# Eight staging buffers for expert weights, with all high halves on ScalarE and the low halves split between VectorE and GpSimd

## What was changed

There are eight staging buffers, one for each chunk of an expert. All eight high halves are made by ScalarE: in the first slot of an expert two ahead of each of the two relus and four after the token copy. VectorE makes the low halves of chunks 0 to 3 at the start of its slot and of chunk 4 at the end, GpSimd those of chunks 5 to 7. A load waits only for the low half of the same chunk of the previous expert.

```diff
--- before.py
+++ after.py
@@ -47,13 +47,14 @@
     NOWHERE = 4.0 * N
     SLOTS = N // P + E
     CH = DC + FC // 2
-    STAGE = 4
+    LOWV = 5
+    LOWP = CH - LOWV
     YR = 4
     SCALE = float(D) ** -0.5
     NMASK = 3
     SK = H * NS
     assert D * 2 == P and H * D == DM and F == 2 * DM and DM == 512 and NQ % 2 == 0
-    assert 3 * SK <= P and SK == 32 and NT >= 4 and CH == 2 * DC and STAGE == DC
+    assert 3 * SK <= P and SK == 32 and NT >= 4 and CH == 2 * DC and DC < LOWV < CH
 
     routed = nc.dram_tensor("routed", (E * REGION, ROW), F32, kind="Internal").ap()
 
@@ -141,7 +142,7 @@
         WL = [None, None]
         WH[0] = sb(two, "WH0", [P, CH, F], F32R)
         WL[0] = sb(two, "WL0", [P, CH, F], F32R)
-        est = [sb(two, f"est{i}", [P, F], F32) for i in range(STAGE)]
+        est = [sb(two, f"est{i}", [P, F], F32) for i in range(CH)]
         assert nc.sbuf_base <= attn_end
         WH[1] = sb(two, "WH1", [P, CH, F], F32R)
         WL[1] = sb(two, "WL1", [P, CH, F], F32R)
@@ -224,10 +225,9 @@
         counts_done = sem("counts_done")
         route_step = sem("route_step")
         route_done = sem("route_done")
-        est_in = [sem(f"est_in{i}") for i in range(STAGE)]
+        est_in = [sem(f"est_in{i}") for i in range(CH)]
         ew_high = sem("ew_high")
         ew_lowv = sem("ew_lowv")
-        ew_highp = sem("ew_highp")
         ew_lowp = sem("ew_lowp")
         xs_in = sem("xs_in")
         xs_T = sem("xs_T")
@@ -357,18 +357,18 @@
             def load_expert(e):
                 for c in range(CH):
 
-                    if c >= DC:
-                        sp.wait_ge(ew_lowv, DC * e + (c - DC + 1))
+                    if not isinstance(e, int) and c < LOWV:
+                        sp.wait_ge(ew_lowv, LOWV * e + (c + 1 - LOWV))
                     elif not isinstance(e, int):
-                        sp.wait_ge(ew_lowp, DC * e + (c - DC + 1))
+                        sp.wait_ge(ew_lowp, LOWP * e + (c + 1 - CH))
                     if c < DC:
                         src = w1[bass.ds(e, 1), P * c:P * c + P, :].rearrange("e p f -> (e p) f")
-                        dst = est[c % STAGE][:, :]
+                        dst = est[c][:, :]
                     else:
                         k = c - DC
                         src = w2[bass.ds(e, 1), 2 * P * k:2 * P * k + 2 * P, :].rearrange("e (j p) n -> (e p) j n", p=P)
-                        dst = est[c % STAGE][:, :].rearrange("p (j n) -> p j n", j=2)
-                    sp.dma_start(dst, src).then_inc(est_in[c % STAGE], 16)
+                        dst = est[c][:, :].rearrange("p (j n) -> p j n", j=2)
+                    sp.dma_start(dst, src).then_inc(est_in[c], 16)
 
             load_expert(0)
 
@@ -532,21 +532,17 @@
                 iteration(t, t % 2, None, True, True, True, (t + 3) % NQ if t + 3 < NT else None)
             iteration(NT - 2, 0, None, True, True, True)
 
-            def split_expert(e, par, chunks):
+            def expert_low(e, par, chunks):
 
                 for c in chunks:
-                    pool.wait_ge(est_in[c % STAGE], 16 * ((CH // STAGE) * e + c // STAGE + 1))
-                    stand(pool)
-                    pool.tensor_scalar(WH[par][:, c, :], est[c % STAGE][:, :], 1.0, 1.0, ALU.mult, ALU.mult).then_inc(ew_highp, 1)
-                    pool.wait_ge(ew_highp, DC * e + (c - DC + 1))
-                    pool.tensor_tensor(WL[par][:, c, :], est[c % STAGE][:, :], WH[par][:, c, :], ALU.subtract).then_inc(ew_lowp, 1)
+                    pool.wait_ge(ew_high, CH * e + (c + 1))
+                    pool.tensor_tensor(WL[par][:, c, :], est[c][:, :], WH[par][:, c, :], ALU.subtract).then_inc(ew_lowp, 1)
 
             iteration(NT - 1, 1, None, False, True, True)
-            split_expert(0, 0, range(DC, CH - 2))
             send_row(NT - 2, 0)
-            split_expert(0, 0, range(CH - 2, CH - 1))
+            expert_low(0, 0, range(LOWV, CH - 1))
             send_row(NT - 1, 1)
-            split_expert(0, 0, range(CH - 1, CH))
+            expert_low(0, 0, range(CH - 1, CH))
             pool.sem_inc(y_free, YR - 1)
 
             def send_tiles(e, base):
@@ -572,13 +568,13 @@
             pool.wait_ge(counts_done, 1)
             with pool.register("tiles_before") as base:
                 pool.reg_mov(base, 0)
-                split_expert(1, 1, range(DC, CH))
+                expert_low(1, 1, range(LOWV, CH))
                 send_tiles(0, base)
                 with pool.Fori(1, E // 2) as w:
 
-                    split_expert(pool.snap(2 * w), 0, range(DC, CH))
+                    expert_low(pool.snap(2 * w), 0, range(LOWV, CH))
                     send_tiles(pool.snap(2 * w - 1), base)
-                    split_expert(pool.snap(2 * w + 1), 1, range(DC, CH))
+                    expert_low(pool.snap(2 * w + 1), 1, range(LOWV, CH))
                     send_tiles(pool.snap(2 * w), base)
                 send_tiles(E - 1, base)
                 pool.wait_ge(y_sent, 16 * pool.snap(base))
@@ -685,7 +681,7 @@
             def expert_high(e, par, chunks):
 
                 for c in chunks:
-                    act.wait_ge(est_in[c], 16 * ((CH // STAGE) * e + 1))
+                    act.wait_ge(est_in[c], 16 * e + 16)
                     act.copy(WH[par][:, c, :], est[c][:, :]).then_inc(ew_high, 1)
 
             def iteration(t, par, i, att, moe, row, ahead=None):
@@ -756,6 +752,8 @@
                     move_x(t + 1)
                 if moe:
                     move_lT(t, 1)
+                if last:
+                    expert_high(0, 0, range(DC, CH))
             split_k_high(0, 0, 0)
             split_q_high(0, 0)
             act.wait_ge(dve_const, 7)
@@ -808,6 +806,10 @@
                 with act.Fori(0, tiles) as n:
                     s = act.snap(act.snap(base) + n)
                     for j in range(2):
+                        if split:
+
+                            with act.If(n == 0):
+                                expert_high(act.snap(e + 1), 1 - par, range(2 * j, 2 * j + 2))
                         act.wait_ge(eh_done, 2 * s + (j + 2))
 
                         act.wait_ge(h_T, 2 * s + 1)
@@ -824,7 +826,7 @@
                     if split:
 
                         with act.If(n == 0):
-                            expert_high(act.snap(e + 1), 1 - par, range(DC))
+                            expert_high(act.snap(e + 1), 1 - par, range(DC, CH))
                     act.wait_ge(y_done, s + 2)
 
                     act.wait_ge(y_free, s + 1)
@@ -1013,7 +1015,7 @@
             def expert_low(e, par, chunks):
 
                 for c in chunks:
-                    dve.wait_ge(ew_high, DC * e + (c + 1))
+                    dve.wait_ge(ew_high, CH * e + (c + 1))
                     dve.tensor_tensor(WL[par][:, c, :], est[c][:, :], WH[par][:, c, :], ALU.subtract).then_inc(ew_lowv, 1)
 
             def iteration(t, par, i, att, moe, row, before):
@@ -1105,6 +1107,7 @@
             iteration(NT - 2, 0, None, True, True, True, True)
             iteration(NT - 1, 1, None, False, True, True, True)
             iteration(NT, 0, None, False, False, True, True)
+            expert_low(0, 0, range(DC, LOWV))
             choose(NT - 1)
             weigh(NT - 1, 1)
             position(NT - 1, 1)
@@ -1175,6 +1178,9 @@
                 tiles = dve.value_load(route[0:1, bass.ds(e, 1)], min_val=1, max_val=N // P)
                 with dve.Fori(0, tiles) as n:
                     s = dve.snap(dve.snap(base) + n)
+                    if split:
+                        with dve.If(n == 0):
+                            expert_low(dve.snap(e + 1), 1 - par, range(DC))
                     meta(s + 1, False)
                     for j in range(2):
                         dve.wait_ge(hT_high, 2 * s + (j + 2))
@@ -1182,7 +1188,7 @@
                     x2_lower(s + 1)
                     if split:
                         with dve.If(n == 0):
-                            expert_low(dve.snap(e + 1), 1 - par, range(DC))
+                            expert_low(dve.snap(e + 1), 1 - par, range(DC, LOWV))
                 dve.reg_mov(base, dve.snap(dve.snap(base) + tiles))
 
             with dve.register("tiles_before") as base:
@@ -1414,7 +1420,7 @@
 
             def expert_tile(s, e, par):
 
-                pe.wait_ge(ew_lowv, DC * e + DC)
+                pe.wait_ge(ew_lowv, LOWV * e + DC)
                 pe.wait_ge(x2_high, s + 1)
                 pe.wait_ge(x2_low, s + 1)
                 pe.wait_ge(relu, 2 * s + 1)
@@ -1435,7 +1441,8 @@
                         op = pe.transpose(S[j][:, P * c:P * c + P], hbuf[:, P * f:P * f + P], ident[:, :])
                     op.then_inc(h_T, 1)
 
-                pe.wait_ge(ew_lowp, DC * e + DC)
+                pe.wait_ge(ew_lowv, LOWV * e + LOWV)
+                pe.wait_ge(ew_lowp, LOWP * e + LOWP)
                 pe.wait_ge(y_row, s + 1)
                 for j in range(2):
                     pe.wait_ge(hT_high, 2 * s + (j + 2))
```

## The computation

```python
def _moe2_ref(x, w_gate, w1, w2):          # x 3072x512, w1 8x512x1024, w2 8x1024x512
    logits = x @ w_gate
    expert_idx = np.argmax(logits, axis=1)
    logits_shift = logits - logits.max(-1, keepdims=True)
    probs = np.exp(logits_shift)
    probs /= probs.sum(-1, keepdims=True) + 1e-09
    gate_w = probs[np.arange(N), expert_idx]
    out = np.zeros((N, D), dtype=np.float32)
    for e in range(E):
        mask = expert_idx == e
        if not mask.any():
            continue
        h = np.maximum(x[mask] @ w1[e], 0.0)
        out[mask] = gate_w[mask, None] * (h @ w2[e])
    return out.astype(np.float32)
```

## Baseline

| what | value |
| --- | --- |
| time, median of 3 runs | 897.43 us (896.6 to 900.86) |
| profiled execution, its own time | 898.7 us |
| its span | 897.0 us |
| granted TensorE clock, mean | 0.98 |
| PE busy | 833.3 us, 93% |
| VectorE busy | 450.4 us, 50% |
| ScalarE busy | 436.7 us, 49% |
| GpSimd busy | 423.8 us, 47% |
| est loads | 64 of 512 KB, median 4.4 us from issue to landing |

### Profiler output for the unedited kernel

The page is one execution under the profiler, slowest core; times in us unless marked ns, Lnnn a source line. Parts: engine busy times, 40 slices in busy tenths (PEclk is TensorE's granted clock), DMA queues, the critical chain, the costliest instruction groups (busy, mean ns, idle before and its releaser), DMA issues.

```text
span 897.0 us, 17128 instructions
## 1 busy us (share of the span) xinstructions
PE 833.3 (93%) x5349; PEld 710.5 (79%) x5350; DVE 450.4 (50%) x1545; ACT 436.7 (49%) x1031; POOL 423.8 (47%) x538
## 2 busy tenths in 40 slices
PE   3999999999999999999997399999999999996995
PEld 2579888999888998889986278888888888874884
DVE  4876677776777766767756631321312314133120
ACT  5665666765666656667554042422423324243221
POOL 4875655566555566555644515061150610638400
PEclk9999999999999999999998699999999999998998
DMA  9742343333443223341016354161251612545110
GB/s 274 208 107 61 95 106 96 73 73 73 109 102 86 72 73 97 97 102 49 25 36 200 132 208 140 48 212 47 100 162 44 210 59 66 191 138 185 47 38 21
DMA packets 39022, 95.63 MB, mean 107 GB/s; under 512 B 5677, under 2 KB 7725, under 8 KB 38960
## 3 DMA queue, kind: packets, MB, share of 16 engines
q1 hardware_dynamic: 30624, 74.62, 29.8%
q0 software_dynamic: 4160, 12.61, 3.6%
q10 hardware_dynamic: 4176, 7.63, 3.2%
HBM read 80.14 MB, written 15.76 MB: 107 GB/s over the span
## 4 chain that ended last, share of the span: by engine, by line
PE 81%; DVE 5%; ACT 4%; POOL 3%; issue 3%; DMA 2%; SPq 1%; ACTq 0%; POOLq 0%; DVEq 0%
PE HB L1425 16%; PE XB L1297 15%; PE HB L1271 14%; PE bank L1446 12%; PE bank L1450 6%; PE bank L1235 3%; PE bank L1435 3%; PE bank L1220 2%; PE bank L1237 2%; PE bank L1221 2%; DVE LTl L923 2%; PE bank L1210 2%; PE bank L1211 2%; PE HB L1312 2%; ACT LTh L659 2%
## 5 line engine op out<-in xcount | busy, mean ns | idle before, releaser
L450 POOL TENSOR_SCALAR prob<-prob,rinv 128x260 f32<-128x260 f32 x192 | 90.8, 484 | 174.3 <-DVE rinv L872 174.3
L1181 DVE TENSOR_TENSOR hTl<-bank,hTh 128x512 fp32r<-128x512 f32 x56 | 38.8, 692 | 184.0 <-ACT hTh L819 180.2
L609 ACT ACTIVATE prob<-prob,nmax 128x260 f32<-128x260 f32 x192 | 96.8, 508 | 43.6 <-DVE nmax L855 41.8
L566 POOL DMA_INDIRECT out<-yr,ids x28 | 28.8, 1029 | 165.4 <-issue 165.4
L814 ACT ACTIVATE hbuf<-HB 128x512 f32<-128x512 f32 x56 | 33.4, 597 | 123.5 <-PE HB L1425 123.5
L542 POOL TENSOR_TENSOR WL<-est,WH 128x1024 fp32r<-128x1024 f32 x32 | 77.4, 2418 | 2.7
L540 POOL TENSOR_SCALAR WH<-est 128x1024 fp32r<-128x1024 f32 x32 | 34.8, 1086 | 89.9 <-DMA est<-w 89.8
L855 DVE CUSTOM_DVE_ANT_0 prob<-bank,mask 128x260 f32<-128x260 f32 x192 | 74.7, 425 | 4.2 <-PE bank L1211 3.0
L617 ACT COPY pts<-bank 128x512 f32<-128x512 f32 x96 | 55.8, 581 | 41.5 <-PE bank L1221 41.2
L923 DVE TENSOR_TENSOR LTl<-HB,LTh 128x512 fp32r<-128x512 f32 x48 | 33.1, 690 | 84.1 <-ACT LTh L659 84.0
L1446 PE MATMUL bank<-WH,hTh 128*128 128x512 f32 x224 | 64.5, 410 | 8.6 <-POOL WL L542 8.6
(11 more groups left out here) (170 smaller groups left out, 2098.8 us busy)
## 6 DMA issues: line engine op xcount, KB each, us to landing
est<-w SPq DMA_DIRECT2D x64, 512.0 KB, 4.4
kraw<-kT SPq DMA_DIRECT2D x48, 264.0 KB, 4.3
qraw<-qT SPq DMA_DIRECT2D x48, 256.0 KB, 5.2
xs<-routed ACTq DMA_DIRECT2D x29, 257.0 KB, 2.7
vt<-v SPq DMA_DIRECT2D x24, 256.0 KB, 3.1
routed<-padrow SPq DMA_DIRECT2D x8, 257.0 KB, 3.2
wst<-w_in SPq DMA_DIRECT2D x4, 512.0 KB, 7.1
wso<-w_out SPq DMA_DIRECT2D x4, 512.0 KB, 6.9
```

The source lines that it names most:

```text
L450: pool.tensor_scalar(prob[:, h, :], prob[:, h, :], rinv[:, h:h + 1], 1.0, ALU.mult, ALU.mult).then_inc(normed, 1)
L609: act.activation(prob[:, h, :], prob[:, h, :], ACT.Exp, bias=nmax[:, h:h + 1], scale=-1.0, accum_out=esum[:, h, 0:1]).then_inc(exped, 1)
```

## Timing with the edit

The kernel now needs 0.89% less time.

The changed kernel takes 890.28 us (median of 6 runs, 889.08 to 891.68) where the kernel before took 897.87 us (6 runs, 896.6 to 900.86). The ratio is 0.9911, with a 95% interval of 0.9897 to 0.9926: 7.6 us faster. The profiled execution took 890.03 us, its span is 888.3 us; between the two profiled executions (898.7 and 890.03 us) the difference is 8.7 us, about 1 us more than between the medians.

A forecast was written before the change was run, and what follows sets the result against it. TensorE was taken to bound the kernel where the change acts, with slots of 12.71 us. The terms 897.4 - 12.6 + 1.0 + 1.5 + 2.5 gave 889.8 us; predicted 889.5 us, 885.0 to 895.5 holding it 8 times in 10.

The forecast's parts named there:

- the whole loss: At the one-tile expert: 12.58 us lost over two slots, told as GpSimd's wait of 8.64 us and slow matmuls after it.
- 12.6 us less 1.0: At the one-tile expert: 12.6 us taken back, less 1.0 us for a late or contended low half.
- these two moments: After the one-tile expert: GpSimd's third low half ends near 804 us; the second layer wants it at about 805.
- a late or contended low half: Expert stage, at the one-tile expert: 1.0 us set against the 12.6 us gain.
- The relus in the other first slots: Seven first slots: ScalarE comes to relu 0.2 us later, a cost of 1.5 us.
- the step that failed: First slot: the tokens' load shares the DMA with now eight weight loads in flight, a cost of 2.5 us.
- The rival to slower: First slots: tokens 6 us late, then 2 us in six others; relus 1 us each; about 910 us; chance of slower 0.06.

## Review

### Why the prediction was right, and where one of its steps was not

The forecast was 889.5 us with 885.0 to 895.5 (its terms add up to 889.8), and 890.28 us were measured. The direction, the size and the place of the gain were right. Of its costs, one term was twice too large, and one had the right size by luck: its mechanism failed.

**The main cause.** The kernel became 7.6 us faster because TensorE hardly waits any more for the weights of one expert. By the reference's routing seven of the eight experts fill three to five slots of 12.71 us; one fills a single slot, and its successor's weights must be made within it. The kernel before lost 12.58 us there, the kernel after 0.79 us. Nearly all of the 12.58 us (12.3) were a wait of 2.22 us for VectorE's low halves at the start of the successor's slot, the wait of 8.64 us for GpSimd's in its second layer, and the sixteen matmuls behind that, 5.37 us instead of 3.91. The prediction took back the whole loss but told it as the wait for GpSimd and the slow matmuls; the wait for VectorE stands in this line of the timeline before:

```profile
800.56 1.19 PE L1425 MATMUL HB<-WH,x2h 128*128 128x512 f32 x4 [2.22 <-DVE WL L1017]
```

That nothing else was won is shown by putting this expert last, where it has no successor: the unchanged code then takes 884.11 us, 13.4 us less than in the given order, and the changed code 887.44 us, 3.3 us more than the unchanged. The forecast of 12.6 us less 1.0 for this place met 11.8; the costs ahead of it were 3.1 us.

**Which part does it.** The forecast took the buffers and the division as one thing. Neither alone gives the whole: with eight buffers alone 8.85 us stay lost there (893.66 us in all, 3.8 us faster than before), with the new division and places but four buffers 6.18 us (894.98 us, 2.5 us faster). With both but the copies late in the slot it is 4.01 us (892.66 us), and TensorE's wait of 2.20 us for VectorE is then back, while the one for GpSimd stays away. Eight buffers take the loads out of the chain; then VectorE and GpSimd want to copy at the same time, and VectorE's four low halves, which gate the next slot, take 8.46 us where they took 4.63. The new division and the new places avoid this in that slot: all high halves go to ScalarE, whose 64 of them took 1.03 to 1.06 us each in the changed kernel, and VectorE has finished its first four low halves (795.97 us) before GpSimd begins (799.88 us). In the changed kernel GpSimd ends its last low half 0.5 us before TensorE takes it. The forecast had these two moments at 804 and 805 us; they came at 808.08 and 808.60 us, and 3.1 us of the difference are what the change had cost by then. As forecast, ScalarE waited for no load after the first slot.

**What is left there.** The prediction set 1.0 us aside for a late or contended low half. No low half came late for its own matmul, but a contended one delayed other work. Of the 0.79 us that remain, TensorE waits 0.33 us for a relu that comes behind high halves, and 0.25 us for an operand that VectorE makes only after its next four low halves; these took 7.24 us beside GpSimd's, one of them 3.41 us. The timeline of the changed kernel shows both waits:

```profile
804.19 7.24 DVE L1019 TENSOR_TENSOR WL<-est,WH 128x1024 fp32r<-128x1024 f32 x4 [4.09 <-ACT WH L685]
...
808.03 0.42 PEld L1441 LDWEIGHTS bank<-ident,hbuf 128*128 128x128 f32 x4 [0.33 <-ACT hbuf L816]
...
812.81 2.13 PE L1457 MATMUL bank<-WH,hTl 128*128 128x512 f32 x8 [0.25 <-DVE hTl L1187]
```

**The relus in the other first slots.** The prediction let ScalarE's high halves delay the relu by 0.2 us in seven first slots, 1.5 us in all. The changed kernel with the one-tile expert last loses 0.74 us over 26 slots, 0.21 to 0.26 us in each of three first slots, where TensorE's weight loads wait for the relu, and at most 0.03 us in the others. The mechanism was right, the term twice too large. In the first slot of all TensorE waited 0.41 us for a relu.

**The first slot: the step that failed.** The prediction gave 2.5 us to the tokens' load, said to be slowed by eight weight loads in flight. The second slot did begin 2.64 us late in the profiled run, but the agreement is luck: the load took 6.45 us against 7.31 before, and TensorE's waits inside the slot were no longer (0.41 and 1.26 us against one of 1.75). The 2.64 us are made of other parts. First, 0.74 us ahead of the slot's first matmul (515.44 against 514.70 us): 0.18 us are from before VectorE's copy of the pad positions, and 0.56 us come behind its start. The copy took 2.76 us instead of 1.53, because GpSimd's long low half ran beside it, and the pad rows and the tokens behind them were issued later. In the kernel before, such a low half ran beside the next copy instead (2.32 us), on which the pad rows do not wait. With that low half held back the copy took 0.32 us, and the first matmul came 10.52 us after the copy's start instead of 12.62. Second, 0.37 us until the second layer starts, not divided further. Third, 1.53 us in the second layer, which ran at the lower clock. These are the stretches of the kernel before, then of the kernel after (us, busy us of each engine, granted clock as a share of 2.4 GHz, DMA share, GB/s):

```profile
527.00:529.00 2.00, 2.00 (x10) 1.60 (x9) 0.93 (x3) 1.26 (x2) 0.00 (x0) 1.00 0.37 71
```

```profile
527.00:529.00 2.00, 2.00 (x6) 1.52 (x6) 1.87 (x5) 1.09 (x3) 0.00 (x0) 0.50 1.05 385
529.00:531.00 2.00, 2.00 (x8) 1.63 (x7) 1.14 (x1) 2.00 (x3) 0.14 (x1) 0.74 1.06 416
```

The clock is at 1.2 GHz from 527 to 530 us, after TensorE had waited 0.41 us for a relu and 1.26 us for tokens, where before the change it paused for 1.75 us in one piece. In the first slot the clock fell so in all six profiles with eight buffers or with the early copies, and in neither order of the kernel before. What brings it about was not taken apart, so the cause of these 1.53 us stays open. It is not the early high halves alone: with the copies late in the slot TensorE waited 3.75 us for the tokens in the first slot, and the clock fell as well. Whether more loads in flight delay the tokens is open too: in the first slot their load took 5.4, 6.2 and 7.3 us in the three profiles with four buffers and 6.5, 6.6, 6.9, 7.3 and 7.8 us in the five with eight.

**The rival to slower** (tokens late in every first slot, relus late by 1 us in each, 910 us) did not come: in the changed kernel the later first slots cost 0.2 us at most, except the one behind the one-tile expert.

The Trainium skill states in "SBUF — State Buffer", section "SBUF: two separate sides", that VectorE and GpSimd share a pair of ports as an exclusive lock: a VectorE instruction in a 2-port mode, or with two SBUF inputs against a GpSimd instruction that reads SBUF, contends for it, whichever starts first holds it for the whole instruction, and the other is blocked. By that rule VectorE's low halves, which have two SBUF inputs, contend with GpSimd's copies, and the traces agree: with eight buffers alone four of them took 8.46 us beside GpSimd and 4.63 us in the kernel before without it. The end of the copy of eight numbers agrees too: it ended at 505.58 us, when GpSimd's low half ended at 505.55 us. Its start does not show the order of the rule: its record begins at 502.82 us, GpSimd's at 503.20 us. That this copy runs in a 2-port mode no run here shows. The section "Who interferes with whom" of the same page of the Trainium skill adds that ScalarE never waits on anyone there; its high halves took 1.03 to 1.06 us in the trace of the changed kernel, beside GpSimd or not.

### What to carry to other kernels

Look at the shortest instance of a loop whose count is known only at run time: here one expert of one slot held all of the loss that the change won back, and putting it last showed how much there was to win (13.4 us) and what the change costs without it (3.3 us). Early loads and a new place for the copies each gave a part only (3.8 and 2.5 of the 7.6 us): taking the loads out of a chain moves a part of the wait to what comes next in it. Before an engine is given long instructions, see which short ones of its neighbour on the critical path run beside them.

### What the runs showed of the hardware

- A copy of eight numbers on VectorE took 2.76 us with a GpSimd `tensor_tensor` of 128x1024 beside it and 0.32 us without.
- With eight buffers alone, GpSimd and VectorE both paid: a rounding copy of 128x1024 on GpSimd took 1.97 us with VectorE's low halves beside it and 1.04 us without, a low half 3.19 and 2.37 us, and VectorE's four low halves 8.46 us where they took 4.63 in the kernel before.
- With eight buffers alone, behind a wait of TensorE of 6.04 us, 24 matmuls took 8.41 us, at a granted clock of 0.50 for most of that time, where they take 5.60 elsewhere.
- In the first slot of the changed kernel two waits of 0.41 and 1.26 us close together were followed by 1.2 GHz for about 3 us, where in the kernel before one wait of 1.75 us was not.
